# Logits of one expert by TensorE, kept raw weights and moved routing steps at the seam of two expert layers

**Profile.** How to read it: one execution, slowest core, us unless ns; L and a number is a source line. 1 busy time by engine, 2 the same in 40 slices (tenths; PEclk the granted TensorE clock), 3 DMA queues, 4 the chain that set the end, 5 groups by cost and what they waited for, 6 DMA issues and landing times.

```text
span 413.4 us, 7404 instructions
## 1 busy us (share of the span) xinstructions
PE 378.6 (92%) x2828; PEld 341.8 (83%) x2828; DVE 264.2 (64%) x489; ACT 170.5 (41%) x216; POOL 78.5 (19%) x69
## 2 busy tenths in 40 slices
PE   4999998799999999999279699999999999999990
PEld 3888887599889998898268599898989899898980
DVE  2876876847999888897375245847474636547420
ACT  2355443414542444335032335755364554455310
POOL 1010000423143432423100323501111030100100
PEclk9999999999999999999869899999999999999996
DMA  8999999499999999999708879965666476410100
GB/s 280 355 378 377 361 342 399 132 367 391 389 391 387 390 380 362 362 345 339 252 6 287 298 238 354 334 230 218 240 228 217 169 261 204 183 66 2 51 25 8
DMA packets 61490, 109.56 MB, mean 265 GB/s; under 512 B 7812, under 2 KB 19972, under 8 KB 61328
## 3 DMA queue, kind: packets, MB, share of 16 engines
q1 hardware_dynamic: 50704, 94.39, 64.1%
q0 software_dynamic: 4128, 11.04, 7.4%
q10 hardware_dynamic: 6624, 3.65, 2.9%
HBM read 97.97 MB, written 12.68 MB: 268 GB/s over the span
## 4 chain that ended last, share of the span: by engine, by line
PE 83%; DMA 6%; DVE 5%; issue 2%; ACT 2%; POOLq 0%; POOL 0%; SPq 0%; ACTq 0%; DVEq 0%
PE ps_h L1290 36%; PE ps_y L1323 26%; PE ps_s L1159 3%; PE ps_u L1171 3%; PE ps_o L1192 3%; PE ps_r L1205 3%; PE ps_y L1335 3%; PE ps_t L1261 3%; PE ps_o L1184 2%; DMA xg<-x_rows,slot_id 2%; DMA next_rows<-next_lg,slot_id 2%; DMA logits<-next_rows 1%; DMA table<-in_consts 1%; DVE product L972 1%; DVE w_lo L942 1%
## 5 line engine op out<-in xcount | busy, mean ns | idle before, releaser
L942 DVE TENSOR_TENSOR w_lo<-raw,w_hi 128x2048 fp32r<-128x2048 f32 x48 | 109.2, 2286 | 32.1 <-ACT w_hi L692 32.1
L692 ACT CAST w_hi<-raw 128x2048 fp32r<-128x2048 f32 x48 | 90.6, 1902 | 4.4 <-PE ps_y L1323 3.5
L1290 PEld LDWEIGHTS ps_h<-x_f,raw 128*128 128x128 f32 x768 | 89.1, 195 | 2.8 <-issue 2.0
L1290 PE MATMUL ps_h<-x_f,raw 128*128 128x128 f32 x768 | 89.7, 278 | 1.5 <-ACT x_f L697 1.5
L1323 PE MATMUL ps_y<-w_hi,h_hi 128*128 128x512 f32 x176 | 72.1, 410 | 1.6 <-DVE h_lo L953 1.6
L953 DVE SCALAR_TENSOR_TENSOR h_lo<-ps_h,h_hi 128x512 fp32r<-128x512 f32 x48 | 33.1, 689 | 60.4 <-ACT h_hi L701 60.4
L1323 PE MATMUL ps_y<-w_hi,h_lo 128*128 128x512 f32 x176 | 69.6, 396 | 0.0
L1323 PE MATMUL ps_y<-w_lo,h_hi 128*128 128x512 f32 x176 | 69.4, 394 | 0.0
L701 ACT ACTIVATE h_hi<-ps_h 128x512 fp32r<-128x512 f32 x48 | 28.7, 597 | 96.0 <-PE ps_h L1290 96.0
L507 POOL DMA_INDIRECT xg<-x_rows,slot_id x22 | 31.1, 1411 | 170.3 <-issue 85.0
L972 DVE SCALAR_TENSOR_TENSOR product<-yo,w_wide 128x512 f32<-128x512 f32 x64 | 40.2, 684 | 0.0
(11 more groups left out here) (155 smaller groups left out, 388.3 us busy)
## 6 DMA issues: line engine op xcount, KB each, us to landing
raw<-in_moe_w SPq DMA_DIRECT2D x72, 1024.0 KB, 7.6
q_t<-in_q_cols SPq DMA_DIRECT2D x16, 192.0 KB, 6.2
k_t<-in_k_cols SPq DMA_DIRECT2D x16, 192.0 KB, 6.3
x_rows<-rows ACTq DMA_DIRECT2D x8, 384.0 KB, 7.6
out<-zero SPq DMA_DIRECT2D x1, 3072.0 KB, 12.4
k_in<-in_k_rows SPq DMA_DIRECT2D x15, 192.0 KB, 6.6
v_in<-in_v_rows SPq DMA_DIRECT2D x15, 192.0 KB, 7.2
w_wide<-w_next SPq DMA_DIRECT2D x1, 2048.0 KB, 15.2
```

Of the source, the lines that this page charges most:

```text
L692: nc.scalar.copy(w_hi[c], raw[:, 4 * job.par + c, :]).then_inc(hi_done[c], 1)
L942: nc.vector.tensor_tensor(w_lo[c], raw[:, 4 * job.par + c, :], w_hi[c].bitcast(F32), ALU.subtract).then_inc(lo_done[c], 1)
L1290: last = pe.matmul(dst, wt[:, kk * QF + fb * P:kk * QF + (fb + 1) * P], xt[:, kk, :], start=(kk == 0 and z == 0), stop=(kk == KD - 1 and z ...
```

**Starting point.**

| | before |
|---|---|
| median of three runs | 414.97 us (412.55 to 415.54) |
| profiled execution, time / span | 415.3 us / 413.4 us |
| mean granted TensorE clock | 0.974 |
| PE (TensorE) busy | 378.6 us, 92% |
| DVE (VectorE) busy | 264.2 us, 64% |
| ACT (ScalarE) busy | 170.5 us, 41% |
| POOL (GpSimd) busy | 78.5 us, 19% |
| HBM read / written | 97.97 MB / 12.68 MB |

**Computes.**

```python
x = attention(q, k, v)                      # 1536 x 512
# layer 1: tokens with x @ w_skip > 0 go to their best expert, the others pass unchanged
e_idx = argmax(xc @ w_gate); gate_w = softmax value of that expert
for e in range(8):
    h = maximum(xc[mask] @ w1[e], 0.0)
    y[mask] = gate_w[mask, None] * (h @ w2[e])
x[do_compute] = xc + y
# layer 2: logits = x @ w_gate2; the first `capacity` tokens of each expert are kept
h = maximum(einsum('ecd,edf->ecf', disp, w1), 0.0)
y = einsum('ecf,efd->ecd', h, w2)
out[i] = gate_w[i] * y[expert_idx[i], pos[i]] if keep[i] else 0
```

**Change tried.** Five things are changed. Jobs 10 and 11 use the raw weights that jobs 8 and 9 left in the buffers, so 8 loads of 1 MB are gone. The logits are loaded back by SyncE's queue. The logits of job 7 are made by TensorE: the finished rows are turned in the middle of `hidden` of job 8, ScalarE copies them out, and four products with the gate weights follow. Routing steps of layer 2 are put at other places between the pieces of jobs 8 to 10, and the low part of job 9's last chunk of w2 is made by GpSimd. GpSimd reads the number of passes later, and has one drain ahead of the last two scatters.

```diff
@@ -336,7 +341,8 @@
                 self.tb, self.cap, self.groups, self.fpg = self.kind + 1, P * (self.kind + 1), 2 * (self.kind + 1), 4 // (self.kind + 1)
-                self.n, self.half = r * RUN + at, r * (RUN // 2) + at // 2
+                self.n = r * RUN + at
+                self.load = r * (RUN // 2 - 1) + (at if at < E + SPLIT else max(at - SPLIT, at % 2 + E)) // 2
                 pair = (at - ALONE) // 2
@@ -477,7 +483,13 @@
                              ).then_inc(w_wide_in, 16)
-                for job in jobs[2:]:
+                for job in jobs[2:E + SPLIT]:
+                    for c in range(4):
+                        load_part(job, c)
+                for a in range(2):
+                    hold(sp, next_free[a], r * 64 + 64)
+                sp.dma_start(logits2[:], next_rows.rearrange("(g p) e -> p g e", p=P)).then_inc(lg2_in, 16)
+                for job in jobs[ALONE:]:
                     for c in range(4):
@@ -543,6 +555,12 @@
                     bounds_check=N - 1, oob_is_err=False).then_inc(yo_free[job.par], 16)
+
+            def split_w2(job):
+
+                hold(pool, hi_done[3], job.n + 1)
+                nc.gpsimd.tensor_tensor(w_lo[3], raw[:, 4 * job.par + 3, :], w_hi[3].bitcast(F32),
+                                        ALU.subtract).then_inc(lo_done[3], 1)
@@ -566,14 +584,15 @@
                     scatter_first(job, r * E + (job.at + 1))
-                win.read(r)
-
+
+                split_w2(jobs[E + 1])
                 hold(pool, ids_ready[1], r + 1)
...
                     gather_late(job)
+                win.read(r)
                 hold(pool, idle_out_ready, r + 1)
@@ -588,6 +607,7 @@
                 last = late[E - 1]
+                nc.gpsimd.drain()
                 hold(pool, block_scaled, r + 1)
@@ -682,7 +702,7 @@
-                act.wait_ge(raw_landed[4 * job.par + c], job.half * 16 + 16)
+                act.wait_ge(raw_landed[4 * job.par + c], job.load * 16 + 16)
                 if c < 2 and job.at == ALONE:
@@ -732,11 +752,13 @@
-            def load_logits():
-
-                for a in range(2):
-                    act.wait_ge(next_free[a], r * 64 + 64)
-                act.dma_start(logits2[:], next_rows.rearrange("(g p) e -> p g e", p=P)).then_inc(lg2_in, 16)
+            def copy_y():
+
+                act.wait_ge(y_turned, r + 1)
+                nc.scalar.copy(y_f[:], ps_t[:, KD * P:].rearrange("p (k n) -> p k n", k=KD)).then_inc(y_f_done, 1)
+
+            def exp_late():
+
                 act.wait_ge(shifted[1], r + 1)
@@ -751,10 +773,17 @@
                     if nxt.kind == 0:
-                        copy_x(nxt)
+                        if nxt.at != E:
+                            copy_x(nxt)
                         split(nxt, 2)
+                        if nxt.at == E:
+                            copy_x(nxt)
                         scale(this)
                         split(nxt, 3)
+                        if nxt.at == E:
+                            copy_y()
+                        if nxt.at == E + 1:
+                            exp_late()
                         relu(nxt, 0)
@@ -767,8 +796,6 @@
                             relu(nxt, g)
-                    if this.at == E - 1:
-                        load_logits()
                 win.read(r)
@@ -974,6 +1001,12 @@
+            def last_logits(job):
+
+                dve.wait_ge(next_free[job.par], r * 64 + 16 * (job.at // 2))
+                dve.wait_ge(last_summed, r + 1)
+                nc.vector.tensor_copy(next_lg[:, job.par, :], ps_e[:, LOGITS_AT:LOGITS_AT + E]).then_inc(fin_stored, 1)
+
             def this_pass(chain):
@@ -1035,6 +1068,9 @@
                 carry(carried2, 0, G, kept8, E).then_inc(carried_ready[1], 1)
+
+            def late_place():
+
                 place(slots1, 2 * P, rank2, range(G), slots_ready[1])
@@ -1098,27 +1134,28 @@
                         idle_place(chain)
+                split(jobs[E], 2)
                 add_y(jobs[E - 1])
-                next_logits(jobs[E - 1], range(E))
-                split(jobs[E], 2)
                 relu(jobs[E], 0)
+                last_logits(jobs[E - 1])
                 split(jobs[E], 3)
...
                 late_choose(chain)
+                split(jobs[E + 1], 2)
                 late_ranks(chain)
-                split(jobs[E + 1], 2)
                 relu(jobs[E + 1], 0)
+                late_place()
+                relu(jobs[E + 1], 1)
                 dve.wait_ge(slots_mapped[1], r + 1)
                 find_ids(2, slot_id1, ids_ready[1], chain)
-                split(jobs[E + 1], 3)
-                relu(jobs[E + 1], 1)
                 late_gates(chain)
                 late_windows(chain)
-                late_end(chain)
                 for job in jobs[E + SPLIT:]:
...
                         relu(job, 0)
+                        if job.at == E + SPLIT:
+                            late_end(chain)
                         split(job, 3)
@@ -1262,12 +1299,12 @@
-            def hidden(job, c):
+            def hidden(job, c, between=None):
...
                 if job.kind == 0:
-                    pe.wait_ge(raw_landed[4 * job.par + c], job.half * 16 + 16)
+                    pe.wait_ge(raw_landed[4 * job.par + c], job.load * 16 + 16)
                 else:
@@ -1287,6 +1324,8 @@
                             for kk in range(KD):
+                                if between and fl == job.fpg // 2 and kk == 0:
+                                    between()
                                 last = pe.matmul(dst, wt[:, kk * QF + fb * P:kk * QF + (fb + 1) * P], xt[:, kk, :],
@@ -1312,11 +1351,13 @@
-            def output(job, c):
+            def output(job, c, between=None):
...
                 for fb in range((c - 2) * QB, (c - 1) * QB):
+                    if between and fb % QB == QB // 2:
+                        between()
                     wait_output(job, c, fb)
@@ -1359,6 +1400,22 @@
                 map_slots(idle_slots, 1, idle_carried, NV * SPLIT, 0, idle_mapped)
+
+            def turn_y():
+
+                pe.wait_ge(y_taken, jobs[E - 1].n + 2)
+                for kk in range(KD):
+                    last = pe.transpose(ps_t[:, (KD + kk) * P:(KD + kk + 1) * P],
+                                        yo[:, jobs[E - 1].par, kk * P:(kk + 1) * P], ident)
+                last.then_inc(y_turned, 1)
+
+            def last_logits():
+
+                pe.wait_ge(y_f_done, r + 1)
+                for kk in range(KD):
+                    last = pe.matmul(ps_e[:, LOGITS_AT:LOGITS_AT + E], y_f[:, kk, :], iw[:, kk, P + 1 + E:],
+                                     start=(kk == 0), stop=(kk == KD - 1))
+                last.then_inc(last_summed, 1)
@@ -1395,19 +1452,17 @@
                         idle_map()
-                    output(this, 2)
-                    if this.at == E:
-                        late_count()
-                    elif this.at == E + 1:
-                        late_gates()
+                    output(this, 2, late_map if this.at == E + 1 else None)
                     if this.at != E + 1:
...
                         turn(nxt)
-                    hidden(nxt, 0)
-                    if this.at == E:
-                        late_map()
+                    hidden(nxt, 0, {E - 1: turn_y, E: late_count}.get(this.at))
+                    if this.at == E - 1:
+                        last_logits()
+                    elif this.at == E + 1:
+                        late_gates()
                     elif this.at == E + 2:
```

More of the change, by code:

```diff
@@ L95 @@
 LAST_AT = 64
+LOGITS_AT = 256
 BODY_STEPS = 66
@@ L230, in program @@
         next_lg = sb("next_lg", [P, 2, E])
+        y_f = sb("y_f", [P, KD, P])
         slots1 = sb("slots1", [P, G, 2 * P], BF16)
@@ L324, in program @@
         yo_free = [sem(f"yo_free{a}") for a in range(2)]
+        y_turned = sem("y_turned")
+        y_f_done = sem("y_f_done")
+        last_summed = sem("last_summed")
         w_turn = sem("w_turn")
```

**Effect.** The edit saved 4.2% of the run time.

| | before | after |
|---|---|---|
| median | 414.05 us (4 runs, 412.55 to 415.54) | 396.27 us (4 runs, 395.4 to 398.12) |
| ratio after / before | | 0.9577, 95% interval 0.9524 to 0.9629 |
| span of the profiled execution | 413.4 us | 394.5 us |
| mean granted TensorE clock | 0.974 | 1.0 |
| HBM read | 97.97 MB | 89.58 MB |

The kernel is faster by 4.2%, 17.8 us.

A forecast was written before the change was run, and what follows sets the result against it. TensorE bounds nearly everywhere, but at the layers' seam the chain from job 7's logits through scatter, load and ranking to job 10's gather does. 415.0 - 17.5 + 1.3 + 1.5 = 400.3; forecast 401.0 us, range 397.0 to 406.0.

The forecast's parts named there:

- under 1 us either way: GpSimd's drain ahead of the last two scatters: forecast to change the time by under 1 us, faster or slower.
- the forecast's sum of 400.3: Whole kernel: 415.0 less 17.5 us won back, plus 1.3 us TensorE work and 1.5 us remaining wait.
- TensorE's idle 8.85 us for the counts of tokens goes: Layer 2's counts: idle 8.85 us goes if scatter and load fall to 4.5 and 4 us; otherwise 3.5 us stays.
- the scatter starts 0.8 us earlier: Scatter of job 7's logits: starts hardly earlier, about 0.8 us by a count of the pieces.
- don't shorten anything themselves: The saved weight loads: no gain by themselves, as TensorE waits for no weights here.
- 2.5 us and 1.5 us come back from the granted clock: TensorE's clock: 5.55 us at 0.50 give back about 2.5 us, 30.30 us at 0.94 some 1.5 us.
- 3 us of TensorE's 4.53 us idle between the counts and job 10's first product go: Between 214.70 and 235.20 us: 3 us gone, the gather no longer behind gates, windows and pass count read.
- 1.5 us are left of the wait: Wait for job 10's rows: 1.5 us added to the forecast time for what remains of it.
- GpSimd might hold up VectorE's ranking: Strongest way to slower: GpSimd far over 10 us on w2's low part, delaying gathers and ranking; about 420 us, slower chance 0.02.
- Making the logits on TensorE costs 1.3 us and frees 1.6 us: Job 7's logits: turns and products add about 1.3 us of TensorE; its 1.6 us wait for VectorE goes.

**Why the prediction was wrong.**

**The step that failed is the drain.** The forecast gave GpSimd's added drain "under 1 us either way". It gave no reason for that price, and didn't ask what the end of the program is made of. The drain is worth 4.5 us: with the drain alone added to the old kernel, the time from the start of the last scatter to the end fell from 8.03 to 3.54 us (410.1 us in all), and with it taken out of the new kernel it rose from 3.56 to 8.06 us (401.3 us in all, right at the forecast of 401.0). That time grows by 0.083 us with each indirect DMA that GpSimd has issued since its last drain: with one drain placed so that 2, 30 or all 56 of them come behind it, it was 3.56, 5.84 and 7.96 us. The new kernel's drain pays for 54 while GpSimd is idle and TensorE still works. The old trace showed this stretch without naming it: the last scatter starts at 405.37 us in a span of 413.4 us, and behind it the profile has no instruction. With 4.5 us more, the forecast's sum of 400.3 would have been 395.8 us; 396.3 were measured. (As a gain that is 19.2 us against 17.8, since the forecast counted from 415.0 and the four old runs have a median of 414.05.)

**The rest went as forecast in size, in part by luck: 14.7 us expected, 14.0 measured.** The 14.0 us are the change of the time from the first product of job 8, the first job of layer 2, to the last scatter, 216.98 us before and 203.00 us after; it is called the seam here, as nearly all of it (13.4 us) lies ahead of job 10's first product.

- *TensorE's idle 8.85 us for the counts of tokens goes, because the scatter and the load of the logits no longer have the weight loads beside them.* Right. They took 3.5 and 2.5 us (7.08 and 5.03 before; 4.5 and 4 were the estimates). With the 8 loads left out of the old kernel, and nothing else changed, it took 406.9 us and its seam was 7.4 us shorter. That the scatter starts 0.8 us earlier was wrong, and small: from job 8's first product it is 6.83 us before and 6.72 us after. The sentence that the saved loads "don't shorten anything themselves" was meant of weights that TensorE might wait for, and so it is true; but the saved traffic is the largest part of the change.
- *2.5 us and 1.5 us come back from the granted clock.* Right: it is 1.00 throughout the new trace, where it was 0.50 for 5.55 us and 0.94 for 30.30 us. Behind job 10's first product the new kernel is 0.61 us shorter though the 0.89 us of the gates' products now stand there, which makes the 1.5 us. The clock makes waits dearer than they look: with the read of the pass count put back ahead of the gathers, TensorE waited 4.1 us longer, and job 10's first 129 products then ran at 0.85 and took 16.58 us in place of 14.21 us. What tips it stays open: in one run it fell to 0.89 behind a wait of 1.1 us, and in the new kernel it did not fall behind one of 1.0 us.
- *3 us of TensorE's 4.53 us idle between the counts and job 10's first product go, as the gather of job 10's rows no longer stands behind the read of the pass count, and 1.5 us are left of the wait.* The cause was right: the gather starts 1.40 us behind the step that makes the slots, where it started 9.46 us behind it, and the wait for the rows fell from 2.8 to 1.0 us. The size was wrong: the idle time fell to 3.58 us, so 0.95 us went and not 3, since the wait of 0.9 us for the gates went too, but 1.3 us are a new wait, for a relu of VectorE held up by GpSimd, and 0.6 us one for the slots. The sum didn't suffer much, by luck: it charged the 1.5 us that stay although they are what 4.53 less 3 leaves already, so the same remainder stands in it twice.
- *GpSimd might hold up VectorE's ranking.* That stood in the forecast as the way to a slower kernel, with far over 10 us; the mechanism was right and the size not. GpSimd's subtraction took 4.52 us, and VectorE's addition of two SBUF inputs, 0.17 us by itself, took 4.35 us beside it. With that subtraction given back to VectorE the seam was 1.6 us shorter. With it started only after the slots were made, and the slots made ahead of a relu, it was 2.2 us shorter.
- *Making the logits on TensorE costs 1.3 us and frees 1.6 us.* About right, and so nothing: it costs 0.66 us of turns and 0.96 us of products. With VectorE making them as of old, all else new, the old wait of 1.6 us was back, the time was 397.0 us and the seam 0.15 us longer.

**The main causes of the measured 17.8 us**, then, from the profiled executions: 7.4 us by the weights not loaded again, since the scatter and the load of the logits took 3.3 and 2.6 us without those loads beside them in place of 7.1 and 5.0 us; 4.5 us by the drain; and the remaining 6.6 us by the order of the steps, above all by the gathers no longer behind the read of the pass count. With that read alone put back the new kernel took 403.0 us and lost 6.9 us of seam, as much as the other moved steps and the read together had won (209.86 us against the 209.55 us of the old kernel with the weights kept). The parts hang together, since each stands in the same chain and a longer wait in it brings the low clock back: with the weights loaded again in the new kernel it lost 6.9 us too (401.9 us), but by another way, with 9.2 us for the scatter and the load and 5.8 us for the gather, which took 3.7 us in the old kernel.

The fastest of these kernels is the new one with GpSimd's subtraction held until the slots are made: 394.85 us, ratio to the old kernel 0.9534 (0.9495 to 0.9572). Its seam is 2.2 us shorter in the profile; the interval overlaps that of the new kernel (0.9524 to 0.9629), and the two were timed in different series (the old kernel's median was 413.39 us in its series, 414.05 us in the other), so the times alone don't set them apart.

**What to carry to other kernels.**

Subtract the start of the last instruction from the span before anything else: of the 8.0 us there 4.5 could be moved by one line. On a kernel that issues many indirect DMAs from GpSimd, try one drain of GpSimd where it is idle, shortly before its last ones. Where a chain of small transfers sets the pace, ask which bulk loads run beside it, and what an engine waits for ahead of each step that the step doesn't need. Where work is given to GpSimd, see that no VectorE instruction that the chain waits for falls into its time, one with two SBUF inputs above all; one with a single SBUF input was held up too (1.02 us in place of 0.17 us). And where a forecast subtracts only part of an idle time, don't charge the rest again.

**What the runs showed of the hardware.**

- From the start of the last scatter the end of the program takes 3.4 us and another 0.083 us for each indirect DMA of GpSimd since its last drain (3.56, 5.84 and 8.06 us for 2, 30 and 56); a drain ahead of the first indirect DMA does next to nothing (7.96 us). What GpSimd does in those 0.083 us no run here shows.
- The scatter of 128 rows of 8 values takes 3.3 us with no 1 MB loads beside it and 7.1 us with them, the load of 48 KB of logits 2.6 and 5.0 us, the gather of 128 rows of 512 values 3.5 and 5.8 us (the last with the weights loaded again in the new kernel).
- GpSimd takes 4.52 us for the float32 subtraction of 128x2048 that VectorE does in 2.28 us, and each can hold up the other: 4.35 us for VectorE's step of 0.17 us, and 6.34 us for GpSimd's own when VectorE was first.
